# Earlier loads for half of the second weight, x transfers on one queue, and a wider spread of a folded product

**Trace summary.** How to read it: one execution, slowest core, us unless ns; L and a number is a source line. 1 busy time by engine, 2 the same in 40 slices (tenths; PEclk the granted TensorE clock), 3 DMA queues, 4 the chain that set the end, 5 groups by cost and what they waited for, 6 DMA issues and landing times.

```text
span 917.7 us, 14810 instructions
## 1 busy us (share of the span) xinstructions
PE 873.6 (95%) x5721; PEld 804.7 (88%) x5721; DVE 475.4 (52%) x773; ACT 449.8 (49%) x661; POOL 71.7 (8%) x64
## 2 busy tenths in 40 slices
PE   5976988999999999999999999999999999999996
PEld 3655988899999999999999999988888888888885
DVE  5786878687686787787776444731121212011111
ACT  6865776765766765766754224633121212212211
POOL 2000000000000000000000000003221221212221
PEclk9998999999999999999999999999999999999998
DMA  9777334244244244235234217010020202020001
GB/s 350 216 218 247 99 97 136 81 114 138 68 133 128 65 121 134 74 106 148 78 88 123 62 28 274 1 61 0 1 69 1 69 1 69 1 70 0 22 14 37
DMA packets 65753, 85.86 MB, mean 94 GB/s; under 512 B 8208, under 2 KB 51856, under 8 KB 65680
## 3 DMA queue, kind: packets, MB, share of 16 engines
q1 hardware_dynamic: 65328, 84.74, 30.6%
q10 hardware_dynamic: 352, 0.13, 0.1%
HBM read 45.22 MB, written 11.01 MB: 61 GB/s over the span
## 4 chain that ended last, share of the span: by engine, by line
PE 78%; DVE 8%; ACT 5%; issue 4%; DMA 2%; SPq 1%; ACTq 1%; DVEq 0%
PE acc L836 17%; PE hb L816 17%; PE hb L957 11%; PE acc L979 8%; PE bQ L957 5%; PE bR L957 5%; PE bP L979 3%; PE acc L910 2%; PE bP L888 2%; PE bP L885 2%; DVE W L1159 2%; PE bR L898 2%; PE bR L866 1%; PE bQ L866 1%; PE hb L910 1%
## 5 line engine op out<-in xcount | busy, mean ns | idle before, releaser
L816 PE MATMUL hb<-xHL,winH 128*128 128x384 f32 x768 | 161.0, 344 | 9.6 <-DVE g_sb L1270 8.1
L816 PEld LDWEIGHTS hb<-xHL,winH 128*128 128x128 f32 x768 | 132.4, 189 | 12.5 <-DVE g_sb L1270 8.6
L836 PE MATMUL acc<-gH,woutH 128*128 128x384 f32 x384 | 129.5, 337 | 6.2 <-DVE gL L1223 4.4
L1361 POOL TENSOR_TENSOR pL<-p_sb,pH 128x512 fp32r<-128x512 f32 x48 | 67.0, 1397 | 834.3 <-ACT pH L1117 834.3
L836 PE MATMUL acc<-gH,woutL 128*128 128x384 f32 x384 | 129.1, 336 | 0.0
L836 PE MATMUL acc<-gL,woutH 128*128 128x384 f32 x384 | 128.9, 336 | 0.0
L1055 ACT CAST gH<-g_sb 128x384 fp32r<-128x384 f32 x128 | 65.8, 514 | 123.8 <-DVE g_sb L1270 123.8
L1270 DVE SCALAR_TENSOR_TENSOR g_sb<-t_sb,hb 128x384 f32<-128x384 f32 x128 | 71.0, 554 | 95.1 <-ACT t_sb L1065 89.8
L1065 ACT ACTIVATE t_sb<-hb,cst 128x384 f32<-128x384 f32 x128 | 74.2, 580 | 63.6 <-PE hb L816 50.0
L816 PE MATMUL hb<-xHL,winL 128*128 128x384 f32 x384 | 87.7, 336 | 0.0
L1223 DVE TENSOR_TENSOR gL<-g_sb,gH 128x384 fp32r<-128x384 f32 x128 | 70.6, 552 | 19.2 <-ACT gH L1055 19.2
(11 more groups left out here) (150 smaller groups left out, 1585.8 us busy)
## 6 DMA issues: line engine op xcount, KB each, us to landing
F<-QKc SPq DMA_DIRECT2D x48, 146.2 KB, 3.1
F<-QKs SPq DMA_DIRECT2D x48, 146.2 KB, 3.1
xHL<-yHL SPq DMA_DIRECT2D x48, 144.0 KB, 2.7
QKs<-in_qk_x_dram SPq DMA_DIRECT2D x8, 768.0 KB, 4.7
AR<-in_a_re_x_dram SPq DMA_DIRECT2D x8, 576.0 KB, 3.9
AI<-in_a_im_x_dram SPq DMA_DIRECT2D x8, 576.0 KB, 5.0
v_sb<-in_v_dram SPq DMA_DIRECT2D x24, 192.0 KB, 2.6
x_dram<-x_sb SPq DMA_DIRECT2D x24, 192.0 KB, 2.1
```

Of the source, the lines that this page charges most:

```text
L816: mm = pe.matmul(o, w[:, kk * DF1 + ft * P:kk * DF1 + (ft + 1) * P], xv(u)[:, 2 * kk + part, :], start=(i == 0), stop=(i == 8))
L836: mm = pe.matmul(acc[m][:, 0:UNIT], w[:, ft * DM + m * P:ft * DM + (m + 1) * P], gg[:, (n % 3) * UNIT:(n % 3 + 1) * UNIT], start=(ft == 0 ...
L1361: pool.tensor_tensor(pL[:, (n % 3) * UNIT2:(n % 3 + 1) * UNIT2], p_sb[:, (n % 2) * UNIT2:(n % 2 + 1) * UNIT2], pH[:, (n % 3) * UNIT2:(n % ...
```

**Starting point.**

| what | before |
|---|---|
| time, median of 3 | 920.77 us (920.21 to 922.41) |
| the profiled execution | 919.53 us, span 917.7 us |
| TensorE busy (PE) | 873.6 us, 95% |
| VectorE busy (DVE) | 475.4 us, 52% |
| ScalarE busy (ACT) | 449.8 us, 49% |
| TensorE busy in the first 185 us | 152.68 us |

**Task.**

```python
x = attn(q, k, v, a_re, a_im).transpose(0, 2, 1, 3).reshape(B * S, H * D)   # 3072 x 384
h = x @ w_in                                    # 384 -> 2048
x = (h * clip(h + 3, 0, 6) / 6) @ w_out         # 2048 -> 384
a, b = x @ w1, x @ w2                           # 384 -> 1024, twice
out = (a * b @ w3) @ w_out2                     # 1024 -> 1024 -> 384
```

**Modification.**

`wo2_sb` moves to the memory of `t_sb`, `g_sb`, `gH` and `gL`, and `w_out_at` turns the order of w_out's rows in their home by half, so that pieces 4 and 5 have raw homes free of the fold's operands. Their loads are issued with chunk 1 and wait for nothing; the split into high parts waits for the fold's end, as the loads of pieces 6 and 7 do. The order and the slots of the splits change, ScalarE issues no x transfer any more (it had issued three of six for chunks 0 and 2), five and three of the fold's products move to slots 8 and 11 of stage -1, and steps of the chains and stages move by a slot or two.

```diff
@@ -92,6 +92,7 @@
         woutL = at("woutL", FT1 * DM, F32R)
         x_at = where[0]
         xHL = at("xHL", 4 * KT * UNIT, F32R)
+        t_at = where[0]
         t_sb = at("t_sb", UNIT)
         g_sb = at("g_sb", UNIT)
         gH = at("gH", 3 * UNIT, F32R)
@@ -138,8 +139,8 @@
 
 
         w3t_sb = at("w3t_sb", FT2 * DF2, F32, wout_at)
-        wo2_sb = at("wo2_sb", FT2 * DM, F32, wout_at + 4 * FT2 * DF2)
-        assert FT2 * (DF2 + DM) <= 2 * FT1 * DM
+        wo2_sb = at("wo2_sb", FT2 * DM, F32, t_at)
+        assert FT2 * DM <= 8 * UNIT and FT2 * DF2 <= FT1 * DM * 3 // 2
 
 
 
@@ -287,20 +288,20 @@
         units = range(-2, NU)
         PADS = 12
 
-        ORDER_W = (0, 1, 4, 2, 5, 6, 7, 3)
-        HIGH_W = dict(zip(((-1, 6), (-1, 8), (-1, 9), (-1, 10), (0, 1), (0, 2), (0, 4), (0, 8)), ORDER_W))
-        LOW_W = dict(zip(((-1, 6), (-1, 9), (-1, 15), (0, 2), (0, 3), (0, 4), (0, 5), (0, 9)), ORDER_W))
+        ORDER_W = (0, 1, 4, 6, 5, 7, 2, 3)
+        HIGH_W = dict(zip(((-1, 6), (-1, 8), (-1, 9), (0, 0), (0, 1), (0, 3), (0, 4), (0, 8)), ORDER_W))
+        LOW_W = dict(zip(((-1, 6), (-1, 8), (-1, 9), (0, 2), (0, 3), (0, 4), (0, 5), (0, 9)), ORDER_W))
 
         def w_ready(i):
 
             return ORDER_W.index(i) + 1
 
-        CHAIN_ACT = {-1: (None, 0, 1, 1, 4, None, 4, None, 7, None, 8, 9, None, None),
-                     0: (3, 4, 5, 6, 7, None, 9, None, 12, None, 12, 14, None, None),
-                     1: (0, 1, 2, 3, 4, None, 6, None, 9, None, 10, 13, None, None)}
-        CHAIN_DVE = {-1: (None, 0, None, 2, 3, 3, 4, 4, 7, 8, 8, 8, 16, 17),
-                     0: (None, 5, None, 6, 7, 8, 9, 10, 12, 12, 12, 12, 14, 16),
-                     1: (None, 1, None, 3, 4, 6, 6, 7, 8, 9, 10, 11, 13, 14)}
+        CHAIN_ACT = {-1: (None, 0, 0, 1, 3, None, 3, None, 8, None, 9, 12, None, None),
+                     0: (2, 3, 4, 5, 7, None, 9, None, 12, None, 13, 14, None, None),
+                     1: (0, 1, 1, 3, 3, None, 6, None, 8, None, 10, 12, None, None)}
+        CHAIN_DVE = {-1: (None, 0, None, 1, 2, 3, 4, 5, 7, 7, 8, 9, 16, 17),
+                     0: (None, 3, None, 6, 7, 8, 9, 11, 12, 12, 13, 14, 14, 15),
+                     1: (None, 1, None, 3, 4, 5, 6, 8, 9, 9, 10, 11, 12, 13)}
 
         def steps(u, sl, chain):
 
@@ -313,8 +314,8 @@
 
         W4 = x2_sb
 
-        W3_MM = {-2: {5: 40}, -1: {0: 7, 1: 1, 3: 1, 4: 2, 5: 3, 6: 4, 8: 6}}
-        W3_COPY = {(-2, 12): (0, 1, 2, 3, 4), (-1, 3): (5,), (-1, 7): (6,), (-1, 8): (7,)}
+        W3_MM = {-2: {5: 41}, -1: {0: 2, 2: 6, 3: 1, 4: 2, 5: 1, 6: 3, 8: 5, 11: 3}}
+        W3_COPY = {(-2, 14): (0, 1, 2, 3, 4), (-1, 4): (5,), (-1, 7): (6,), (-1, 11): (7,)}
         assert sum(sum(n.values()) for n in W3_MM.values()) == FT2 * FT2
         w3_banks = acc + hb
 
@@ -322,13 +323,13 @@
                     + [(i, j) for i in range(len(w3_banks), FT2) for j in range(FT2)])
 
 
-        STAGE = {-1: ((0, 3, 6), (1, 4, 7), (2, 5, 8)), 0: ((2, 8, 11), (4, 9, 12), (6, 10, 13))}
+        STAGE = {-1: ((0, 3, 6), (1, 4, 7), (2, 5, 8)), 0: ((2, 8, 12), (5, 10, 12), (6, 11, 13))}
 
         def chunk(u, sl, stage):
 
             if not -1 <= u < NU - 1:
                 return None
-            at_ = STAGE.get(u, ((1, 5, 9), (3, 6, 11), (4, 8, 12)))[("TK", "S", "YU").index(stage)]
+            at_ = STAGE.get(u, ((1, 5, 8), (3, 6, 10), (4, 7, 12)))[("TK", "S", "YU").index(stage)]
             return CPU * (u + 1) + at_.index(sl) if sl in at_ else None
 
         def scattered(f, b, r):
@@ -376,7 +377,7 @@
 
             return FT1 * u + sl if u >= 0 else None
 
-        X_ON_ACT = {0: (3, 6), 2: (3, 6)}
+        X_ON_ACT = {}
 
         def store_x(eng, g, first, end):
 
@@ -406,15 +407,20 @@
             sp.dma_start(out[vv * UNIT2:(vv + 1) * UNIT2, :].rearrange("(b p) n -> p b n", p=P),
                          o_sb[:, :].rearrange("p (b n) -> p b n", b=TB2)).then_inc(s["out_stored"], 16)
 
+        def w_out_at(ft):
+
+            return (ft + FT1 // 2) % FT1 * DM
+
         def piece(i, t_in, t_out):
 
             if i < PIECES // 2:
                 return t_in[:, :].rearrange("p (k n) -> p k n", k=KT)[:, :, i * WPC:(i + 1) * WPC]
-            n = 4 * DM
-            return t_out[:, (i - 4) * n:(i - 3) * n].rearrange("p (k n) -> p k n", k=KT)
+            return t_out[:, w_out_at(4 * (i - 4)):w_out_at(4 * (i - 4)) + 4 * DM].rearrange("p (k n) -> p k n", k=KT)
 
         def split_H(act, i):
             act.wait_ge(s[f"w_dma{i}"], 16)
+            if i >= PIECES // 2:
+                act.wait_ge(s["w3_row_summed"], FT2)
             act.copy(piece(i, winH, woutH), piece(i, winL_raw, woutL_raw)).then_inc(s["w_high"], 1)
 
         def split_L(eng, i):
@@ -693,12 +699,12 @@
                         sp.dma_start(dst, part).then_inc(s["f_dma2"], 16)
 
             def load_w(i):
-                if i >= PIECES // 2:
+                if i >= PIECES - 2:
                     sp.wait_ge(s["w3_row_summed"], FT2)
                 src = (w_in_x.rearrange("(k p) n -> p k n", p=P)[:, :, i * WPC:(i + 1) * WPC] if i < PIECES // 2
                        else w_out.rearrange("(f p) n -> p f n", p=P)[:, (i - 4) * 4:(i - 3) * 4, :])
                 dst = (piece(i, winL_raw, woutL_raw) if i < PIECES // 2
-                       else woutL_raw[:, (i - 4) * 4 * DM:(i - 3) * 4 * DM].rearrange("p (f n) -> p f n", n=DM))
+                       else woutL_raw[:, w_out_at(4 * (i - 4)):w_out_at(4 * (i - 4)) + 4 * DM].rearrange("p (f n) -> p f n", n=DM))
                 sp.dma_start(dst, src).then_inc(s[f"w_dma{i}"], 16)
 
             def load_x2(vv):
@@ -750,10 +756,13 @@
                         if g == 0:
                             load_w(2)
                             load_w(3)
+                        if g == 1:
+                            load_w(4)
+                            load_w(5)
                         if g == 2:
                             for i in range(len(w3_banks), FT2):
                                 store_w3(i)
-                            for i in range(4, PIECES):
+                            for i in range(6, PIECES):
                                 load_w(i)
                     if (g := chunk(u, sl, "TK")) is not None and g + CPU < NC:
                         if g % CPU == 1:
@@ -833,7 +842,7 @@
                     pe.wait_ge(s["mlp1_out_dve"], u)
                 for m in range(KT):
                     for i, (w, gg) in enumerate(((woutH, gH), (woutH, gL), (woutL, gH))):
-                        mm = pe.matmul(acc[m][:, 0:UNIT], w[:, ft * DM + m * P:ft * DM + (m + 1) * P],
+                        mm = pe.matmul(acc[m][:, 0:UNIT], w[:, w_out_at(ft) + m * P:w_out_at(ft) + (m + 1) * P],
                                        gg[:, (n % 3) * UNIT:(n % 3 + 1) * UNIT],
                                        start=(ft == 0 and i == 0), stop=(ft == FT1 - 1 and i == 2))
                 mm.then_inc(s["mlp1_step"], 1)
```

**Effect.** Change in run time: +0.51%.

The changed kernel takes 925.37 us (median; 924.75 to 926.86), 1.0051 times the kernel before, with a 95% interval of 1.0038 to 1.0065: slower by half a per cent; the median of the kernel before, with two more executions, is 921.03 us. The profiled execution took 925.37 us, with a span of 923.5 us; TensorE is busy for 877.7 us of it, at a mean granted clock of 0.989 as before.

What follows compares the result with a forecast made beforehand. It took TensorE to bound the kernel over the whole span, but ScalarE's in-order work to set the gap as layer one begins; the shrunken gap, less a possible second wait, summed to some 4 us less: 916.5 us, range 911 to 922.

Steps and rivals of the forecast that it cites:

- the moved steps there give nothing: In the steady units, where TensorE is nearly always busy, the moved steps were to give nothing.
- The first relu 3 to 5 us earlier: At the start of layer one, ScalarE's relu of slot 0, at 87.88 us before, was to start 3 to 5 us earlier.
- The terms taken off ScalarE's path: Before the first relu: a wait (1.52 us), the split of piece 2 (1.47) and x issues (2.19), together 5.2 us.
- no wait for piece 4: On ScalarE directly before the first relu: the 1.52 us wait for the transfer of piece 4 was to go.
- no split of piece 2: On ScalarE before the first relu: the split of piece 2, 1.47 us, was to move to stage 0.
- no issues on ScalarE: On ScalarE before the first relu: issuing three x transfers, 2.19 us, was to go.
- two exponentials more: The unit's decays' exponentials, moved behind chunk 2's cast, were to add about 2.3 us, partly in time ScalarE waited anyway.
- issuing chunk 0's x by SyncE alone: Shorter waits from SyncE issuing chunk 0's x were perhaps to give 1 us back.
- That an earlier relu ends the kernel earlier: With the earlier relu, TensorE's 8.06 us gap in layer one was to shrink to 3 to 5 us; sum some 4 us less.
- The strongest counter-case: Early loads and six SyncE issues land chunk 2's x 4 to 6 us later; ScalarE waits for piece 6: about 924 us.
- Piece 6 behind the fold's end, 1 to 2 us: Split right behind slot 0, piece 6 might leave a second, shorter wait of 1 to 2 us.

**Why the prediction was wrong.**

The forecast was 916.5 us, some 4 us less; measured were 925.37 us, 4.3 us more than the 921.03 us of the kernel before (ratio 1.0051).

**The main cause: the moved slots of the chains and chunks from stage 0 on.** The prediction dealt with them in one sentence, that TensorE is nearly always busy in the steady units and so the moved steps there give nothing. That is the step that failed: it put this term at nothing. That an engine is busy bounds what a better order can give; it doesn't bound what a worse order can take. With all slots from stage 0 on put back as they were, and all else of the change kept, the kernel took 919.90 us, 0.9985 times the kernel before (0.9975 to 0.9995). With those of stages 1 to 5 alone put back it took 920.92 us (1.0008), so these carry about 4 us (1.0051 to 1.0008), and those of stage 0 about 2 us (1.0008 to 0.9985).

**How the steady stages lose.** ScalarE's step 11, a sine (1.16 us) and a table load (1.28 us), moved from slot 13 to slot 12, ahead of the cast of the last chunk's y, and VectorE's step 12 (3.6 us) likewise ahead of its half of that y. In stage 2 the y was finished at about 290.3 us instead of 284.0, where the stage itself ran 4 us late. On SyncE six x transfers, 20 transfers of the next unit and the store of the unit's result stand behind that y in one queue; the store was issued 6.4 us later. ScalarE's next step 3 waited 0.48 us for it and did steps 3 and 4, five activations, in one slot, and TensorE's transposes waited 1.56 us for the state instead of 0.78. With five entries of the tables put back (ScalarE's steps 2, 4 and 11, VectorE's 12 and 13) the kernel took 920.91 us, 1.0002 times the kernel before; with the same five but for step 11 it took 927.28 us (1.0066). The entries don't add up: VectorE's two alone made it worse (928.92 us), since VectorE then waited 3.5 us for ScalarE's late cast and had its 3.6 us still ahead of the next gated tile. The chain of waits is read from single executions; that the slots cause the loss is shown by the times.

The Trainium skill ("ScalarE: Activation LUTs", section "What ACT_TABLE_LOAD costs") puts a table load at about 1.28 us and adds a drain of about 1.38 us for every switch to a different set. The trace agrees on the load, 1.28 us; it shows no drain: the load at 287.69 us starts 0.02 us after the sine's end, the cast behind it starts at 288.98, 0.01 us after the load's end. The measurement decides.

**How stage 0 loses.** VectorE's step 11 moved from slot 12 to slot 14, behind the last chunk's y of slot 13. SyncE loads the next decays after that step, and so behind six x transfers: at 159.3 us instead of 148.5. In stage 1 ScalarE waited 2.19 us for them, with the evacuation of the unit's result behind that wait, and TensorE 3.41 us for the evacuation (1.09 before). With the slots of stage 0 put back the load went out at 148.5 us again, TensorE's wait was 1.10 us, stage 1 took 68.67 us instead of 70.78, and the kernel took 922.69 us (1.0033).

**The first relu 3 to 5 us earlier: it came 0.27 us earlier**, and from 1.8 us earlier to 0.5 later in seven further executions of the same code. The terms taken off ScalarE's path were real: no wait for piece 4 (1.52 us before), no split of piece 2, no issues on ScalarE, and two exponentials more. From the cast of chunk 2's y to the first relu ScalarE needed 12.67 us instead of 15.68, the 3 us at the lower end of the forecast. What the sum left out is that this cast waits for chunk 1's x, which landed 7.01 us after its last issue instead of 4.54, so that the cast started 2.74 us later. The prediction hoped for 1 us from issuing chunk 0's x by SyncE alone; this term had the wrong sign. The six issues took SyncE 4.34 us instead of 2.02, and the loads ahead of chunk 1's x went out 2.3 us later. With chunks 0 and 2 on two queues again, and pieces 4 and 5 still loaded behind chunk 1's x, the cast came at 72.09 us (72.20 before the change); on one queue it came at 73.4 to 75.7 us with these loads there, and at 72.36 us in the one run that loaded them at chunk 0, in place of pieces 2 and 3. So the single queue holds the cast up; what part these loads have in it is open.

**That an earlier relu ends the kernel earlier: it did not.** In the run with pieces 4 and 5 loaded at chunk 0 the first relu came at 85.03 us, 2.6 us earlier than in the changed kernel, but stage 1 began only 0.2 us earlier and the kernel took 927.35 us (1.0073). ScalarE waited 2.81 us for the next unit's decays, loaded behind the weights. That run had put two more pieces ahead of this load; yet in the changed kernel the wait was 0.83 us, and in six other executions with the same slots in stage 0 the load landed only 0.4 to 1.3 us before ScalarE came to it. So a relu 3 to 5 us earlier would have met this second limit, which wasn't looked for. Nor is the split of piece 2 saved: it comes back in stage 0. With every moved slot from stage 0 on put back, the relu of slot 0 was 1.02 us earlier than in the kernel before and that of slot 4 0.86 us later, and between the two ScalarE did three splits instead of two (1.45 us each). Of the forecast 4 us, 0.15% (1.4 us) remain in that run.

**The strongest counter-case** named the right side, and with 924 us nearly the time, but by luck: its cause was late x from the loads and the single queue. Chunk 2's x was indeed late (first matmul at 82.46 us instead of 77.62), but with two queues again the kernel took 924.64 us (1.0052), and without the loads at chunk 1 it was no faster (1.0073): that lateness isn't the loss. The Trainium skill ("DMA: Bandwidth & Descriptors", section "Issuing engines are not separate DMA queues") says that transfers issued by several engines run on the same 16 DMA engines and that only issuing time is saved. The run agrees: on two queues chunk 2's x took 7.60 us from first issue to first matmul, on one 6.18.

**Piece 6 behind the fold's end, 1 to 2 us:** 2.36 us in the changed kernel, 0.87 to 1.10 in the nine runs of the experiments, close.

What stays open: whether ScalarE's step 11 alone, put back, would undo the steady loss, which was not tried, and why stage 0 took 73.7 us (72.02 before) even with its slots put back, of which one more split is a part.

**What to carry to other kernels.**

When a change moves steps in a table of slots, ask for each moved step what now stands behind it on its in-order engine and on the DMA queue that waits for it. Here a step of 2.4 us put ahead of a short cast that feeds a long row of transfers cost 1.1 to 1.9 us in each of stages 2 to 5 (with the four other entries put back), though TensorE is busy for 98 to 99.6% of such a stage. Before counting a gap as gain, look for the next wait that ends close behind it, here the load of the next unit's decays, and ask where the work that leaves the path comes back.

**What the runs showed of the hardware.**

SyncE issued the 20 transfers of a unit in 13.2 us in the kernel before (289.02 to 302.18), some 0.66 us each, so that the place of a store in that queue weighs more than its transfer: the store's three issues take 1.5 to 2.8 us. The load of AI at 87.24 us landed after 11.34 us where the median is 5.1, behind 1.5 MB of weights and beside the transfers of the next unit; in the kernel before it took 11.21 us, behind four pieces of weight. In all eleven traces chunk 1's x landed 1.9 to 2.2 us after the load of the next unit's queries and keys that was issued ahead of it. All 33 table loads of the changed kernel take 1.28 us, and in 29 of them the next instruction starts 0.01 us after the load's end.
